# An attention and two-expert-layer kernel: the longer-list branch tested early, the first head loaded alone, ranks compared three tiles at a time, the first expert's rows in halves

**Profile.** One profiled execution on the slowest core, in us unless ns is written; L12 is line 12 of the kernel. 1 busy time (PEld: TensorE's weight loads), 2 busy tenths in 40 slices (PEclk: granted clock), 3 DMA queues, 4 the chain that ended last, 5 costly groups with the idle time before them and its releaser, 6 DMA issues.

```text
span 748.0 us, 11996 instructions
## 1 busy us (share of the span) xinstructions
PE 703.4 (94%) x4202; PEld 640.8 (86%) x4202; DVE 474.7 (63%) x943; ACT 414.8 (55%) x801; POOL 214.9 (29%) x219
## 2 busy tenths in 40 slices
PE   4999999999899998999999999999999994999994
PEld 3799999998788897899999999999999994788883
DVE  2999999998899998553243334223233335499992
ACT  2788888889788887453243324223222232478880
POOL 5757766667766643003000000000000003013111
PEclk9999999999999999999999999999999996899998
DMA  4021220216020001352121126111112134399980
GB/s 148 22 90 45 79 85 23 86 50 226 22 86 22 22 22 46 123 170 63 52 79 37 55 84 226 57 57 57 57 57 84 57 135 151 119 328 375 386 314 24
DMA packets 43839, 78.95 MB, mean 106 GB/s; under 512 B 3961, under 2 KB 22401, under 8 KB 43776
## 3 DMA queue, kind: packets, MB, share of 16 engines
q1 hardware_dynamic: 41792, 74.46, 29.9%
q0 software_dynamic: 1280, 3.65, 1.3%
q10 hardware_dynamic: 704, 0.02, 0.1%
HBM read 63.99 MB, written 8.39 MB: 97 GB/s over the span
## 4 chain that ended last, share of the span: by engine, by line
PE 85%; DVE 4%; ACT 3%; issue 2%; POOL 1%; DMA 1%; DVEq 0%; ACTq 0%; POOLq 0%
PE psum L573 27%; PE psum L593 13%; PE psum L499 8%; PE psum L485 7%; PE psum L689 6%; PE psum L729 6%; PE psum L475 4%; PE psum L476 3%; PE psum L442 2%; PE psum L451 2%; PE psum L611 1%; PE psum L508 1%; PE psum L706 1%; ACT exps L781 1%; PE psum L603 1%
## 5 line engine op out<-in xcount | busy, mean ns | idle before, releaser
L573 PE MATMUL psum<-xt_hi,w_split 128*128 128x384 f32 x768 | 205.9, 339 | 1.3 <-POOL tokens L1244 1.3
L573 PEld LDWEIGHTS psum<-xt_hi,w_split 128*128 128x128 f32 x768 | 140.6, 189 | 2.9 <-POOL tokens L1244 1.6
L1025 DVE TENSOR_TENSOR w_split<-weight_raw,w_split 128x1024 fp32r<-128x1024 f32 x100 | 118.3, 1220 | 21.7 <-ACT w_split L806 21.5
L573 PE MATMUL psum<-xt_lo,w_split 128*128 128x384 f32 x384 | 129.2, 336 | 0.0
L1101 DVE TENSOR_TENSOR act_raw<-silu,psum 128x384 f32<-128x384 f32 x48 | 26.6, 554 | 148.3 <-PE psum L573 148.3
L774 ACT CAST et_hi<-psum 128x384 fp32r<-128x384 f32 x192 | 88.1, 488 | 29.2 <-PE psum L485 28.5
L806 ACT CAST w_split<-weight_raw 128x1024 fp32r<-128x1024 f32 x100 | 101.4, 1054 | 4.4 <-DMA weight_raw<-in_moe_w_dram 3.2
L999 DVE TENSOR_TENSOR et_lo<-psum,et_hi 128x384 fp32r<-128x384 f32 x192 | 96.9, 546 | 7.8 <-ACT et_hi L774 7.3
L781 ACT ACTIVATE exps<-masked,row_bias 128x768 f32<-128x768 f32 x96 | 91.2, 950 | 17.1 <-DVE row_bias L990 16.2
L485 PE MATMUL psum<-ident,exps 128*128 128x128 f32 x576 | 92.5, 274 | 4.2 <-DVE et_lo L999 3.9
L990 DVE CUSTOM_DVE_ANT_0 masked<-psum,penalty 128x768 f32<-128x768 f32 x96 | 91.4, 952 | 6.4 <-issue 3.1
(11 more groups left out here) (143 smaller groups left out, 1151.4 us busy)
## 6 DMA issues: line engine op xcount, KB each, us to landing
weight_raw<-in_moe_w_dram SPq DMA_DIRECT2D x64, 512.0 KB, 5.5
q_lh<-q_hl SPq DMA_DIRECT2D x32, 192.0 KB, 2.9
weight_raw<-in_moe_w_gate_dram SPq DMA_DIRECT2D x12, 512.0 KB, 3.7
weight_raw<-in_moe_w_val_dram SPq DMA_DIRECT2D x12, 512.0 KB, 3.6
weight_raw<-in_moe_w_out_dram SPq DMA_DIRECT2D x12, 512.0 KB, 3.8
q_raw<-in_q_dram SPq DMA_DIRECT2D x8, 384.0 KB, 3.9
k_raw<-in_k_dram SPq DMA_DIRECT2D x8, 384.0 KB, 4.3
v_raw<-in_v_dram SPq DMA_DIRECT2D x8, 384.0 KB, 4.8
```

What stands on the lines that cost most here:

```text
L573: m = pe.matmul(psum[:, bank, 0:HALF], wt[:, i % SLOTS, w], x[b][:, kk, cols], start=(n == 0), stop=(n == 3 * KD - 1))
L1025: dve.tensor_tensor(w_lo[:, i % SLOTS], weight_raw[:, i % STAGES], w_hi[:, i % SLOTS].bitcast(f32), ALU.subtract).then_inc(s_lo)
```

**Timings so far.**

| what | value |
|---|---|
| device time, median of 3 runs | 752.24 us (748.27 to 753.67) |
| the profiled execution's own time | 749.58 us, span 748.0 us |
| busy PE, DVE, ACT, POOL | 94%, 63%, 55%, 29% of the span |
| 0 to 10 us: PE busy | 0.24 us |
| 622 to 637 us: PE busy, granted clock | 4.63 us, 0.50 |
| 637 to 645 us: PE busy, granted clock | 7.76 us, 0.67 |
| 645 to 700 us: PE, DVE, ACT busy; DMA share | 54.57, 53.05, 44.54 us; 0.88 |
| 700 to 738 us: PE, DVE busy; DMA share | 38.00, 32.57 us; 0.71 |
| mean of VectorE's subtraction into et_lo, 128x384 | 546 ns |

**Reference program.**

```python
# q, k, v: (2, 8, 768, 64) f32; proj: (64, 6)
q_bucket, k_bucket = sign bits of q @ proj, k @ proj as a number below 64
scores = where(q_bucket == k_bucket, q @ k.T / 8, -1e9)
attn_out = softmax(scores) @ v
x = attn_out as (1536, 512)
# first layer, d_ff = 1536
xn = x / sqrt(mean(x * x) + 1e-6) * rms_g
x = (silu(xn @ w_gate) * (xn @ w_val)) @ w_out
# second layer: 8 experts of 512 -> 1024 -> 512, top 1, only tokens with a positive skip score
do_compute = x @ w_skip > 0
e_idx = argmax(x[do_compute] @ w_gate2); gate_w = softmax probability of that expert
out = x; out[do_compute] += gate_w * (relu(xc @ w1[e_idx]) @ w2[e_idx])
```

**Change tried.** Head 0's q and k each get a load of their own, k's on ScalarE's queue; ScalarE makes their high parts and VectorE the low parts; GpSimd's splits start after these. The transpose of two small vectors moves behind the preparation of head 0. The copy of the logits out of PSUM goes, and their readers read PSUM. Ranks are compared in four instructions of three tiles instead of 12 of one. The first expert's rows are transposed into two PSUM banks and split in two halves. The length of the longest list is loaded and tested as soon as each engine has ended its own program; the wait for the scatters stands behind the branch.

```diff
-        load_pair(0)
+        sp.dma_start(q_raw[:, 0, 0], head_rows(q, 0, 0)).then_inc(s_first_q, DMA)
+        sp.dma_start(v_raw[:, 0], v[0, 0:2].rearrange("h (p j) d -> p h j d", p=P)).then_inc(s_pair[0], DMA)
+        sp.dma_start(q_raw[:, 0, 1], head_rows(q, 0, 1)).then_inc(s_pair[0], DMA)
+        sp.dma_start(k_raw[:, 0, 1], head_rows(k, 0, 1)).then_inc(s_pair[0], DMA)
...
         pe.wait_ge(s_const, CONST)
+        for step in range(8):
+            prep_head(0, step)
         pe.wait_ge(s_vload, 2 * DMA)
         pe.transpose(o_ps[:, 0:2 * KD], vectors_raw[:, :], ident[0:2 * KD, 0:2 * KD]).then_inc(s_vec)
-        for step in range(8):
-            prep_head(0, step)
...
+        act.dma_start(k_raw[:, 0, 0], head_rows(k, 0, 0)).then_inc(s_first_k, DMA)
         act.dma_start(proj_raw[0:D, :], proj).then_inc(s_projload, DMA)
...
+        act.wait_ge(s_first_q, DMA)
+        act.copy(q_split[:, 0, :, 0:D], q_raw[:, 0, 0]).then_inc(s_first_hi)
+        act.wait_ge(s_first_k, DMA)
+        act.copy(k_split[:, 0, :, 0:D], k_raw[:, 0, 0]).then_inc(s_first_hi)
...
+        for n, (raw, split) in enumerate(((q_raw, q_split), (k_raw, k_split))):
+            dve.wait_ge(s_first_hi, n + 1)
+            dve.tensor_tensor(split[:, 0, :, D:2 * D], raw[:, 0, 0], split[:, 0, :, 0:D].bitcast(f32),
+                              ALU.subtract).then_inc(s_split_dve)
         dve.wait_ge(s_projload, 2 * DMA)
...
-        dve.wait_ge(s_pair[0], n_pair(0))
-        for n, (raw, split) in enumerate(((q_raw, q_split), (k_raw, k_split))):
-            dve.tensor_scalar(split[:, 0, :, 0:D], raw[:, 0, 0], 1.0, 0.0, ALU.mult, ALU.add).then_inc(s_split_dve)
-            dve.wait_ge(s_split_dve, 2 * n + 1)
-            dve.tensor_tensor(split[:, 0, :, D:2 * D], raw[:, 0, 0], split[:, 0, :, 0:D].bitcast(f32),
-                              ALU.subtract).then_inc(s_split_dve)
...
-        dve.tensor_copy(logits[:, :, :], logit_ps.rearrange("p (t e) -> p t e", e=E + 1)).then_inc(s_route)
-        dve.wait_ge(s_route, LOGITS)
...
-        for t in range(NT):
-            dve.tensor_scalar(rank_hot[:, t], count_up[:, :], rank[:, t:t + 1], None, ALU.is_equal).then_inc(s_route)
+        for t in range(0, NT, HOT_TILES):
+            tiles = slice(t, t + HOT_TILES)
+            dve.tensor_tensor(rank_hot[:, tiles], count_up[:, :].unsqueeze(1).to_broadcast([P, HOT_TILES, P]),
+                              rank[:, tiles].unsqueeze(2).to_broadcast([P, HOT_TILES, P]),
+                              ALU.is_equal).then_inc(s_route)
...
-        split_gathered(0)
+        for half in range(2):
+            cols = slice(half * DM // 2, (half + 1) * DM // 2)
+            act.wait_ge(s_xg, n_xg(0, half))
+            act.copy(xg_hi[:, 0, cols], psum[:, half, cols]).then_inc(s_xg_hi)
...
+        pool.wait_ge(s_split_dve, 2)
         split_head(0, "v")
...
     for engine in (sp, pe, act, dve, pool):
         engine.wait_ge(s_route, MOST)
-        engine.wait_ge(s_result, E)
-        for i in range(2):
-            engine.wait_ge(s_scatter[i], DMA * E // 2)
     busiest = nc.values_load(most[0:1, 0:1], min_val=0, max_val=TOK)
     with nc.If(busiest > P):
+
+        for engine in (sp, pe, act, dve, pool):
+            engine.wait_ge(s_result, E)
+            for i in range(2):
+                engine.wait_ge(s_scatter[i], DMA * E // 2)
...
+    for engine in (sp, pe, act, dve, pool):
+        for i in range(2):
+            engine.wait_ge(s_scatter[i], DMA * E // 2)
```

More of the change, by code:

```diff
@@ L111, in lsh_attention_then_two_moe_layers @@
     room.close()
-    logits = alloc(ctx, "logits", [P, NT, E + 1])
     best = alloc(ctx, "best", [P, NT])
@@ L147, in lsh_attention_then_two_moe_layers @@
     logit_ps = psum[:, G_BANK, HALF:HALF + NT * (E + 1)]
+    logits = logit_ps.rearrange("p (t e) -> p t e", e=E + 1)
     place = psum[:, PLACE_BANK, 0:(NT + 1) * E].rearrange("p (t e) -> p t e", e=E)
@@ L155, in lsh_attention_then_two_moe_layers @@
     s_pair = [signal(f"s_pair{i}") for i in range(2)]
+    s_first_q, s_first_k, s_first_hi = signal("s_first_q"), signal("s_first_k"), signal("s_first_hi")
     s_split, s_split_dve = signal("s_split"), signal("s_split_dve")
@@ L195, in n_pair, with head_rows @@
         return 3 * DMA * (pair // 2 + 1)
+    def head_rows(t, b, h):
+        return t[b, h].rearrange("(p j) d -> p j d", p=P)
     def n_swap(h):
@@ L322, in lsh_attention_then_two_moe_layers, with n_xg @@
     FIRST_SQUARE, FIRST_TURN, FIRST_SCORE = 1, 12, 4
+    def n_xg(e, half=1):
+        return half + 1 if e == 0 else e + 2
     def pumped_at():
@@ L435, in prep_head @@
                     if h == 0:
-                        pe.wait_ge(s_split_dve, 2 if step == QT0 else 4)
+                        pe.wait_ge(s_split_dve, 1 if step == QT0 else 2)
                     else:
@@ L657, in pe_program @@
         for t in range(NT):
-            pe.wait_ge(s_route, RANK_HOT + t)
+            if t % HOT_TILES == 0:
+                pe.wait_ge(s_route, RANK_HOT + t // HOT_TILES)
             m = pe.matmul(psum[:, LIST_BANK, 0:4 * E], rank_hot[:, t],
@@ L667, in transpose_gathered @@
                 wait_yt(pe, NT - NB)
+                wait_yt(pe, NT - NB + 1)
             else:
-                pe.wait_ge(s_xg_lo, e)
+                pe.wait_ge(s_xg_lo, n_xg(e - 1))
             for kk in range(KD):
-                m = pe.transpose(psum[:, 0, kk * P:(kk + 1) * P], x_g[:, e % 4, kk * P:(kk + 1) * P], ident[:, :])
+                bank = 1 if e == 0 and kk >= KD // 2 else 0
+                m = pe.transpose(psum[:, bank, kk * P:(kk + 1) * P], x_g[:, e % 4, kk * P:(kk + 1) * P], ident[:, :])
+                if e == 0 and kk == KD // 2 - 1:
+                    m.then_inc(s_xg)
             m.then_inc(s_xg)
         def up(e):
-            pe.wait_ge(s_xg_hi, e + 1)
-            pe.wait_ge(s_xg_lo, e + 1)
+            pe.wait_ge(s_xg_hi, n_xg(e, 0))
+            pe.wait_ge(s_xg_lo, n_xg(e, 0))
             if e == 0:
@@ L685, in up @@
                 wait_item(pe, i)
+                if e == 0 and kk == KD // 2:
+                    pe.wait_ge(s_xg_hi, n_xg(e))
+                    pe.wait_ge(s_xg_lo, n_xg(e))
                 w = slice(kk * P, (kk + 1) * P)
@@ L713, in down @@
             elif e == 0:
-                pe.wait_ge(s_route, LOGITS)
+                pe.wait_ge(s_route, CHOSEN)
             elif e == 1:
@@ L900, in split_gathered @@
         def split_gathered(e):
-            act.wait_ge(s_xg, e + 1)
+            act.wait_ge(s_xg, n_xg(e))
             if e >= 2:
@@ L941, in dve_copy_yt @@
         dve.tensor_copy(y_t[:, t % 4], psum[:, bank, 0:DM]).then_inc(s_yt_dve)
-    (LOGITS, BEST, BELOW, WINS, BEST_WIN, CHOSEN_ONE, CHOSEN, PROB_SUM, PROB_EPS, GATE, GATE_ENTRIES, ENTRIES, PLACES,
-     RANK) = range(1, 15)
+    (BEST, BELOW, WINS, BEST_WIN, CHOSEN_ONE, CHOSEN, PROB_SUM, PROB_EPS, GATE, GATE_ENTRIES, ENTRIES, PLACES,
+     RANK) = range(1, 14)
     RANK_HOT = RANK + 1
-    LISTED = RANK_HOT + NT
+    HOT_TILES = 3
+    LISTED = RANK_HOT + NT // HOT_TILES
     GATHER, NO_TOKEN, SCATTER, TOTALS, MOST_F, MOST = range(LISTED + 1, LISTED + 7)
@@ L1032, in dve_program @@
         dve.tensor_tensor(proj_split[:, 1], proj_raw[:, :], proj_split[:, 0].bitcast(f32), ALU.subtract).then_inc(s_proj)
-        dve.wait_ge(s_vec, 1)
-        dve.tensor_copy(vectors[:, :], o_ps[:, 0:2 * KD]).then_inc(s_vec_out)
-        dve.wait_ge(s_pair[0], n_pair(0))
-        for n, (raw, split) in enumerate(((q_raw, q_split), (k_raw, k_split))):
-            dve.tensor_scalar(split[:, 0, :, 0:D], raw[:, 0, 0], 1.0, 0.0, ALU.mult, ALU.add).then_inc(s_split_dve)
-            dve.wait_ge(s_split_dve, 2 * n + 1)
-            dve.tensor_tensor(split[:, 0, :, D:2 * D], raw[:, 0, 0], split[:, 0, :, 0:D].bitcast(f32),
-                              ALU.subtract).then_inc(s_split_dve)
         dve.wait_ge(s_const, CONST)
@@ L1046, in dve_program @@
         make_penalty(1)
+        dve.wait_ge(s_vec, 1)
+        dve.tensor_copy(vectors[:, :], o_ps[:, 0:2 * KD]).then_inc(s_vec_out)
         for u in range(LOOPS):
@@ L1177, in split_gathered @@
         def split_gathered(e):
-            dve.wait_ge(s_xg_hi, e + 1)
+            dve.wait_ge(s_xg_hi, n_xg(e))
             dve.tensor_tensor(xg_lo[:, e % 2], psum[:, 0, :], xg_hi[:, e % 2].bitcast(f32),
                               ALU.subtract).then_inc(s_xg_lo)
-        split_gathered(0)
+        for half in range(2):
+            cols = slice(half * DM // 2, (half + 1) * DM // 2)
+            dve.wait_ge(s_xg_hi, n_xg(0, half))
+            dve.tensor_tensor(xg_lo[:, 0, cols], psum[:, half, cols], xg_hi[:, 0, cols].bitcast(f32),
+                              ALU.subtract).then_inc(s_xg_lo)
         for e in range(E + 1):
```

**Estimate beforehand.** TensorE, busy 94% of the span, was taken as the bound, with time won only where it waits: start 3.6 + routing 2.1 + end 2.0 = 7.7 us, from 752.24 to 744.5 us, range 740.5 to 748.5 us.

**Effect.** Faster: a run takes 1.3% less time than it did.

The changed kernel took 740.71 us (median of 4 runs, 739.81 to 741.44), the kernel before 750.25 us in the runs beside it (4 runs, 747.15 to 753.67). The ratio is 0.9867, 95% interval 0.9826 to 0.9909: 9.5 us less, in the forecast's direction and inside its range, 0.2 us above the range's lower end.

A forecast was written before the change was run, and what follows sets the result against it.

The forecast's parts named there:

- The end: After the last scatter's issue: load and branch run beside the scatter, GpSimd's only after its issue; about 2.0 of 5.5 us saved.
- The start: Kernel start: half-size loads let TensorE's first transposes begin earlier, the dense stage behind keeping the gain; 3.6 us.
- The routing: From logits to first expert: copy left out, fewer comparisons, first expert's rows in halves; together 2.1 us.
- The copy of the logits out of PSUM: Routing: the copy took 0.3 us, counted as saved.
- Transposing and splitting the first expert's rows in halves: First expert's start: half of 0.59 and 0.69 us and half of the transposes leave the path; 1.2 us.
- Comparing the ranks three tiles at a time: Routing: twelve VectorE comparisons took 2.80 us, four larger ones would take 2.2; 0.6 us saved.
- its worst case: Start and first expert: some 20 us more at TensorE's lower clock cost 7 to 9 us, leaving 754 us.
- the dense experts kept it: Experts: VectorE, 96% busy at 645 to 700 us, has slots in reserve, so TensorE keeps the routing's 2.1 us.

**Why the forecast came near the gain, and where its sum was wrong.**

**The main cause.** Half of the 9.5 us or somewhat more is the early branch. With the early branch alone on the kernel before, the time fell from 751.15 to 745.18 us (ratio 0.9914, interval 0.9887 to 0.9940), and the time from the last scatter's issue to the end of the execution from 9.67 to 4.75 us. In the kernel before, what followed that issue was its landing after 2.6 us, a 0.5 us load of a register and then TensorE's branch over the code for longer lists, 4.65 us. The changed kernel lets every engine branch when its own part is done, and TensorE's branch ran at 731.8 us, 4.8 us before the last scatter was issued. When TensorE alone was made to wait for the scatters again, its branch of 4.73 us was once more the last thing in the run, and 10.4 us passed behind the last issue instead of 4.8. When the four other engines waited and TensorE did not, it was 7.7 us, with a gap of 2.8 us between SyncE's branch and its next instruction. Most of the rest of the gain is the earlier start, 3.7 us.

**What makes the branch dear.** With TensorE's never-run instructions for the extra tiles left out, its branch took 0.23 instead of 4.65 us. The trace of the kernel before shows six packets of the queue kind "instruction" between 743 and 748 us, when no other transfer ran: two on queue q8 and four on q14. With TensorE alone branching late there were the two on q8 and no others; with TensorE's code left out there were four on q14 and none on q8. So the two on q8 come with TensorE's branch. The Trainium skill, page "Runtime: NRT & Kernel Launch", section "Instruction fetch mechanics", says that a taken branch whose target lies outside the part of the code that an engine holds forces a DMA fetch of it before the engine can go on. The traces agree: the packets and the long branch went together with the code. Both q8 packets lie in the first 1.1 us of the 4.73 us, however, and what fills the rest stays open. That SyncE's 2.8 us have the same cause was not tried apart.

**The end: seen, but given to the wrong engine.** The forecast took 2.0 us for the end, since GpSimd's own load and branch "begin only when its issue ends". It measured 4.8 us. This is the step that failed, and twice. First, the wrong engine was watched. GpSimd's branch costs 0.05 us; what cost was TensorE's, and TensorE had finished its matmuls before the last issue. Secondly, GpSimd's sequencer does not wait for the issue either: in the changed kernel's trace its load started at 736.4 and its branch at 736.9 us, while the indirect DMA's issue ran from 736.61 to 737.59. The 5.5 us between the last landing and the end had been read rightly from the kernel before, but no engine had been named that filled them.

**The start: right in size.** Forecast 3.6 us. The four profiled executions with the new start began the first layer at 296.14, 296.40, 296.90 and 297.35 us, the four with the old start at 300.07, 300.53, 300.57 and 300.59: 3.7 us on average. The transposes began at 6.50 us (forecast about 6.5), after ScalarE's table load, its copy of q and VectorE's subtraction. With the old start put back alone the kernel took 743.68 us, 3.0 us more, with intervals that overlap.

**The routing: 2.1 us forecast, 1.2 seen.** The copy of the logits out of PSUM, left out, gave its 0.3 us. Transposing and splitting the first expert's rows in halves gave 0.9 us of the 1.2 forecast (2.56 to 1.66 us from the first transpose to the first matmul of the expert). Comparing the ranks three tiles at a time gave nothing of the 0.6 forecast, and this step of the forecast failed too: VectorE's comparisons were never the pace. TensorE's twelve list matmuls took 2.71 us in both forms, at the lower of its two clock levels (granted clock 0.50, 1.2 GHz), and with single comparisons put back the stretch from the first comparison to the lists' sum took 3.86 us against 3.87. The forecast summed VectorE's busy time where the consumer overlapped it and was slower.

**The clock, which the forecast had as its worst case.** The forecast feared that TensorE would stay at the lower level for longer at the start and in the first expert. It did not. At the start, matmuls of 384 columns took 0.52 us until about 20.9 us in the kernel before and about 17.4 us in the changed one, 10.8 and 10.9 us behind the first transposes, and 0.34 us from then on. (The granted clock reads 1.00 in this stretch in both traces, so this rests on the durations.) In the first expert the granted clock was 0.50 until about 642 us before and 638 us after, 7.4 and 5.8 us behind its first transposes. By the forecast's own durations, 20 us more at the lower level would cost 20 x (1 - 0.34/0.52) = 6.9 us, the low end of its 7 to 9.

The granted clock did cost something elsewhere. The 32 small matmuls of the logits took 3.64 us where it was at 1.00 throughout (2.4 GHz), and 3.85, 4.15, 5.57, 5.65, 5.87 and 6.03 us with means of 0.92 down to 0.57. Both long and short cases occurred with either start: 3.64, 5.57, 5.65 and 6.03 us with the old, 3.64, 3.85, 4.15 and 5.87 with the new. Eight executions cannot show whether the change shifts the odds. In the changed kernel's trace TensorE was busy without a gap from 613 to 615 us, and the clock fell to 1.2 GHz at 614.6. The profiled pair happened to be at full speed before and not after, which takes 2.2 us off the gain that these two traces show. The stretch from the lists' sum to the transposes of the gathered rows varied too, from 5.6 to 7.0 us over the eight traces. Together these blur a time by up to 3.7 us; the kernel before spreads from 746.2 to 756.6 us over its runs, and what makes up the rest of that was not traced.

**The total.** 3.7 + 1.2 + 4.8 = 9.7 us, against 9.5 measured. The lead at the first expert's first matmul, 3.1 us, was still 3.3 us at the last scatter's issue, so the dense experts kept it, as forecast. The forecast's 7.7 was low by the end's 2.8 us and high by the routing's 0.9. That the two errors have opposite signs is luck: the end's error alone would have left the sum 0.9 us further off. The time of 744.5 us was too high by 2.0 us more, since it was counted down from 752.24 us, and the kernel before had 750.25 us in the later runs. The measured 740.71 us lies only 0.2 us inside the forecast's range.

**What to carry to other kernels.**

A branch over much unrolled code has a price even when the code never runs, and here it was TensorE that paid most; test the condition as soon as each engine's own stream allows, and leave behind the branch only the wait that must be last. For a stretch that no busy time explains, give each microsecond an engine and an instruction before forecasting what moves: the rows of the sequencers in the kernel before show the 4.65 us. A faster producer is worth what the consumer's last start gains, not what its busy time loses.

**What the runs showed of the hardware that was not expected.**

A branch's cost may stand beside its record and not in it: when SyncE branched late, its branch was recorded with 0.05 us and its next instruction came 2.8 us later. If no instruction follows, the span seems to end early: with TensorE's code for extra tiles left out, ten executions were 3.9 to 4.6 us longer than their spans, and those of the kernel before 1.5 to 2.0.

A VectorE operation on 36 elements per partition (bit_weight) took 0.95 to 1.00 us in six of the eight traces and 0.20 in two, at the same place of the program. From the kernel before:

```profile
28.31 1.01 POOL L1225 TENSOR_TENSOR v_split<-v_raw,v_split 128x384 fp32r<-128x384 f32 x1
...
28.36 1.00 DVE L960 SCALAR_TENSOR_TENSOR bit_weight<-projected,powers 128x36 f32<-128x36 f32 x1
```

From the changed kernel:

```profile
24.87 0.20 DVE L988 SCALAR_TENSOR_TENSOR bit_weight<-projected,powers 128x36 f32<-128x36 f32 x1
...
25.81 1.01 POOL L1256 TENSOR_TENSOR v_split<-v_raw,v_split 128x384 fp32r<-128x384 f32 x1
```

It is long where GpSimd's subtraction of v has just begun. Then the exponentials of the fourth and fifth block of queries stand 3.20 to 3.26 us apart, else 2.45, which is 0.8 us. The Trainium skill, page "SBUF — State Buffer", section "Who interferes with whom", says that a VectorE instruction with two inputs in SBUF contends with a GpSimd instruction that reads SBUF; the eight traces agree at this place, both inputs here being in SBUF. It was missing in the changed kernel's trace because GpSimd's work had shifted against VectorE's: the wait was absent in two of the four executions with the new start and in none of the four with the old. So it is in part an accident of timing, and the 3.7 us of the start, an average over these eight, may hold about 0.4 us of it.
